# A two-layer network behind linear attention: the attention state kept compact, the fold phase in a new order, and transfers and GpSimd's sums spread

## The diff under test

- The state is kept as 128 x 4 x 64 instead of 128 x 4 x 128, without the zeros. Its product with the queries is eight matmuls of 64 rows by 64 columns of weights (quarters of the array) instead of four of 128 by 128; the heads are arranged anew on the host, and y lies in two banks. VectorE's state update is one instruction instead of two, and ScalarE's decay works on 64 columns instead of 128.
- The first four steps of the fold phase take one block of w_out2 for four rows each; nine matmuls on zeros (WARM_UP) stand ahead of them. The order of the unit splits, the decays and the x splits in the fold phase is new.
- At the second quad of a batch, the next chunk's keys and queries are loaded ahead of two stores. The first loads for the down projection are spread over four quads instead of two.
- ScalarE waits for the fold's stores one quad later. Ahead of the second layer the units' splits are placed anew, and GpSimd's sums of units 3 to 7 wait for a product of a quad each.

```diff
-FOLD_HALVES = [(row, 0) for row in range(4)] + [(row, 1) for row in range(4)]
-FOLD_HALVES += [(row, part) for row in range(4, J2) for part in range(2)]
+
+
+FOLD_STEPS = [[(row, jc) for row in range(4)] for jc in range(4)]
+FOLD_STEPS += [[(row, jc) for jc in range(4, J2)] for row in range(4)]
+FOLD_STEPS += [[(row, 4 * part + j) for j in range(4)] for row in range(4, J2) for part in range(2)]
 W3_SLOTS = 6
-FOLD_ORDER = [("w3", 0)] + [("w_out2", j) for j in range(4)] + [("w3", n) for n in (1, 2, 3)]
+WARM_UP = 9
+FOLD_ORDER = [(kind, n) for n in range(4) for kind in ("w3", "w_out2")]
 FOLD_ORDER += [("w_out2", j) for j in range(4, J2)] + [("w3", n) for n in range(4, 2 * J2)]
 FOLD_NO = {key: n for n, key in enumerate(FOLD_ORDER)}
-ROW_DONE_AT = {FOLD_HALVES.index((row, 1)): row for row in range(J2)}
+ROW_DONE_AT = {4 + row if row < 4 else 2 * row + 1: row for row in range(J2)}
...
-        state = sb("state", Z + 23552, [P, PAIRS, CHUNK])
+        state = sb("state", Z + 23552, [P, PAIRS, HD])
...
+        def head_of(a, r):
+
+            return 4 * r + 2 * (a // 2) + out_place(a, r)
+
+        def out_place(a, r):
+
+            return (a + r) % 2
+
+        def y_of(a, r):
+
+            o = out_place(a, r)
+            return ps[HD * o:HD * o + HD, Y + r, a // 2 * CHUNK:(a // 2 + 1) * CHUNK]
+
+        def kv_of(a, r):
+            return ps[HD * r:HD * r + HD, KV, 2 * CHUNK + a * HD:2 * CHUNK + (a + 1) * HD]
...
-                    row, part = FOLD_HALVES[j]
-                    sp.dma_start(w3_raw[:, w3_at(j), LO, :], w3_d[row, part]
+                    sp.dma_start(w3_raw[:, w3_at(j), LO, :], w3_d[j]
                                  ).then_inc(w3_loaded[j % W3_SLOTS], 16)
...
                     if b > 0 and q == 1:
                         store_g(C21, n - 2)
                         store_g(C11, n - 1)
+                        if more:
+                            load_k_cols(chunk + 1)
+                            load_q(chunk + 1)
                         store_g(C22, n - 1)
                     if n > 0:
                         store_g(C12, n - 1)
                     store_g(C11, n)
-                    if more and 1 <= q < CPB:
+                    if more and (1 if b == 0 else 2) <= q < CPB:
                         load_k_cols(chunk + 1)
                         load_q(chunk + 1)
                     if n > 0:
@@ -490,10 +512,10 @@
                     if more and 1 <= q < CPB:
                         load_kv(chunk + 1)
                     store_g(C22, n)
-                if n == LAST - 5:
-                    load_raw(B11, 0)
-                if n == LAST - 4:
-                    load_raw(B21, 0)
+                if LAST - 5 <= n < LAST - 1:
+
+                    place = n - (LAST - 5)
+                    load_raw((B11, B21)[place // 2], 0, range(2 * (place % 2), 2 * (place % 2) + 2))
...
-                y, kv = ps[:, Y, :], ps[:, KV, :]
                 if in_batch > 1:
                     pe.wait_ge(state_decayed, (CPB - 2) * (n // CPB) + in_batch - 1)
+
+                heads = [(a, (a + i) % 2) for a in range(PAIRS) for i in range(2)]
                 if in_batch > 0:
-                    for a in range(PAIRS):
-                        nc.tensor.matmul(y[:, a * P:(a + 1) * P], state[:, a, :],
-                                         q_cols[:, parity, a * P:(a + 1) * P],
-                                         start=(a == 0), stop=False, skip_group_check=True)
+                    for a, r in heads:
+                        rows = slice(HD * r, HD * r + HD)
+                        nc.tensor.matmul(y_of(a, r), state[rows, a, :], q_cols[rows, parity, a * P:(a + 1) * P],
+                                         start=(a < 2), stop=False, skip_group_check=True)
                 if in_batch < CPB - 1:
-                    for a in range(PAIRS):
-                        for h in range(2):
-                            head = slice(a * P + h * HD, a * P + h * HD + HD)
-                            nc.tensor.matmul(kv[HD * h:HD * h + HD, head], kv_rows(n)[:, 0, head], kv_rows(n)[:, 1, head],
-                                             start=(a == 0), stop=True, skip_group_check=True)
-                for a in range(PAIRS):
-                    for h in range(2):
-                        last = nc.tensor.matmul(y[HD * h:HD * h + HD, a * P:(a + 1) * P],
-                                                kv_rows(n)[:, 1, (2 * a + h) * HD:(2 * a + h + 1) * HD],
-                                                probs[:, h, a, :], start=(in_batch == 0 and a == 0), stop=True,
-                                                skip_group_check=True)
+                    for a, r in heads:
+                        head = slice(head_of(a, r) * HD, (head_of(a, r) + 1) * HD)
+                        nc.tensor.matmul(kv_of(a, r), kv_rows(n)[:, 0, head], kv_rows(n)[:, 1, head],
+                                         start=(in_batch == 0 and a == 0), stop=True, skip_group_check=True)
+                for a, r in heads:
+                    head = slice(head_of(a, r) * HD, (head_of(a, r) + 1) * HD)
+                    first = in_batch == 0 and (a, r) in ((0, 0), (1, 0))
+                    last = nc.tensor.matmul(y_of(a, r), kv_rows(n)[:, 1, head], probs[:, r, a, :],
+                                            start=first, stop=True, skip_group_check=True)
                 last.then_inc(attn_done, 1)
...
             def fold(n):
-                row, part = FOLD_HALVES[n]
                 slot = w3_at(n)
-                if row >= 4 and part == 0:
-                    pe.wait_ge(fold_copied, row - 3)
                 pe.wait_ge(fold_lo, FOLD_NO["w3", n] + 1)
-                for j in range(4):
-                    jc = 4 * part + j
-                    if n in (0, 4):
+                for j, (row, jc) in enumerate(FOLD_STEPS[n]):
+                    if row >= 4 and jc == 0:
+                        pe.wait_ge(fold_copied, row - 3)
+                    if n < 4 and j == 0 or n == 4:
...
+            pe.wait_ge(zeroed, 1)
+            for _ in range(WARM_UP):
+                nc.tensor.matmul(ps[:, Y, 0:CHUNK], probs[:, 0, 0, :], probs[:, 0, 1, :], start=True, stop=True)
+            for n in range(len(FOLD_STEPS)):
                 fold(n)
...
-            for k in range(len(FOLD_HALVES)):
-                if k % 2 == 0 and 0 <= k // 2 - 2 < CPB:
-                    decay_state(k // 2 - 2)
-                if k + W3_SLOTS < len(FOLD_HALVES):
+            for k in range(len(FOLD_STEPS)):
+                if k % 2 and 0 <= k // 2 - 1 < CPB:
+                    decay_state(k // 2 - 1)
+                if k + W3_SLOTS < len(FOLD_STEPS):
                     fold_piece(FOLD_NO["w3", k + W3_SLOTS])
+                if k == len(FOLD_STEPS) - 1:
+                    x_high(6, 0)
+                    x_high(5, 0)
                 if k in ROW_DONE_AT:
                     store_fold(ROW_DONE_AT[k])
-                if k in (5, 7, 9, 10, 11, 12):
-                    unit_high((5, 7, 9, 10, 11, 12).index(k))
-                if k == 9:
-                    x_high(1, 0)
-                    x_high(2, 0)
+                if k in (5, 7, 9, 11, 12, 13):
+                    unit_high((5, 7, 9, 11, 12, 13).index(k))
+                if k in (9, 11):
+                    x_high(1 if k == 9 else 2, 0)
 
             act.wait_ge(zeroed, 1)
-            x_high(6, 0)
             snap(C11, 0)
-            for p in PREP[3:]:
+            for p in PREP[4:]:
                 x_high(p, 0)
-
-            act.wait_ge(fold_stored[0], 16 * J2 // 2)
-            act.wait_ge(fold_stored[1], 16 * J2 // 2)
...
+                if n == 0:
+
+                    act.wait_ge(fold_stored[0], 16 * J2 // 2)
+                    act.wait_ge(fold_stored[1], 16 * J2 // 2)
...
+                if x_no == 4 * len(DOWN) - 4:
+                    unit_high(UP2_UNIT)
             x1_high(1, 0)
             unit_high(UP2_UNIT + 1)
-            for p in (2, 6, 5, 7):
+            for p in (2, 6, 5):
                 x1_high(p, 0)
             down_post(dn, len(DOWN) - 1, x1_stored)
             snap2(C11, 0)
-            unit_high(UP2_UNIT + 2)
+            x1_high(7, 0)
             for n in range(LAST + 1):
                 b, q = divmod(n, QUADS)
                 leaving = b < BATCH - 1 and q == QUADS - 1
@@ -1078,8 +1104,8 @@
                     x1_high(6, b + 1)
                 if n < LAST:
                     snap2(C11, n + 1)
-                if n < 5:
-                    unit_high(UP2_UNIT + 3 + n)
+                if n < 6:
+                    unit_high(UP2_UNIT + 2 + n)
...
+                elif unit == UP2_UNIT + 2:
+                    pool.wait_ge(dn.used, 4 * len(DOWN))
+                elif UP2_UNIT + 2 < unit < DOWN2_UNIT:
+
+                    pool.wait_ge(up2_done[1], unit - UP2_UNIT - 1)
                 unit_sums(unit)
...
-                    for h in range(2):
```

(86 more changed lines are left out.)

## The program it belongs to

```python
# retention: batch 4, 8 heads, 768 positions, head size 64
for t in range(S):
    state = gamma * state + einsum('bhd,bhe->bhde', k[:, :, t], v[:, :, t])
    y[:, :, t] = scale * einsum('bhd,bhde->bhe', q[:, :, t], state)
x = y.transpose(0, 2, 1, 3).reshape(3072, 512)
# first layer, d_ff 2048
h = x @ w_in
g = where(h >= 1, h, where(h <= -1, 0, (h + 1) ** 2 / 4))
x = g @ w_out
# second layer, d_ff 1024
a, b = x @ w1, x @ w2
out = ((a * b) @ w3) @ w_out2
```

## Baseline

| | before |
|---|---|
| median of 3 runs | 1008.38 us |
| lowest, highest | 1003.98, 1008.71 us |
| the profiled execution's own time | 1005.1 us |
| its span in the profile | 1003.3 us |
| PE (TensorE matmul) busy | 963.0 us, 96% |
| DVE (VectorE) busy | 740.6 us, 74% |
| ACT (ScalarE) busy | 523.1 us, 52% |
| POOL (GpSimd) busy | 142.5 us, 14% |
| mean granted TensorE clock | 0.988 of full speed |

### Its profile

One profiled execution on the slowest core, in us unless ns is written; L12 is line 12 of the kernel. 1 busy time (PEld: TensorE's weight loads), 2 busy tenths in 40 slices (PEclk: granted clock), 3 DMA queues, 4 the chain that ended last, 5 costly groups with the idle time before them and its releaser, 6 DMA issues.

```text
span 1003.3 us, 16068 instructions
## 1 busy us (share of the span) xinstructions
PE 963.0 (96%) x6144; PEld 930.4 (93%) x6144; DVE 740.6 (74%) x1031; ACT 523.1 (52%) x836; POOL 142.5 (14%) x140
## 2 busy tenths in 40 slices
PE   7979999999999999999999999699999999999998
PEld 6757999899899989999999999699999999999998
DVE  5587888768867878997959678966546464698774
ACT  4444677766856879664444444443314141454453
POOL 1552200000011045000000010940000002200000
PEclk9989999999999999999999999899999999999999
DMA  9643553553554366426262434242221114544331
GB/s 326 215 165 113 156 165 104 187 176 128 163 171 148 124 232 230 157 79 236 79 221 79 164 126 149 95 154 84 76 95 64 48 56 139 181 165 144 133 139 74
DMA packets 78637, 144.00 MB, mean 144 GB/s; under 512 B 7520, under 2 KB 47200, under 8 KB 78560
## 3 DMA queue, kind: packets, MB, share of 16 engines
q1 hardware_dynamic: 76896, 140.87, 41.8%
q10 hardware_dynamic: 1664, 2.10, 0.6%
HBM read 90.51 MB, written 52.43 MB: 142 GB/s over the span
## 4 chain that ended last, share of the span: by engine, by line
PE 77%; DVE 12%; DMA 5%; ACT 3%; issue 2%; SPq 1%; ACTq 0%; DVEq 0%
PE ps L640 38%; PE ps L706 30%; PE ps L628 3%; PE ps L584 2%; PE ps L600 2%; DVE x_parts L1304 2%; DMA q_cols<-in_chunks 2%; PE ps L611 2%; DVE weights L1186 2%; DVE g_buf L1271 1%; DMA w_raw<-in_w 1%; DVE raw L1287 1%; DVE u_buf L1268 1%; PE ps L607 1%; DVE probs L1200 1%
## 5 line engine op out<-in xcount | busy, mean ns | idle before, releaser
L640 PE MATMUL ps<-x_parts,weights 128*128 128x384 f32 x2688 | 482.8, 338 | 15.4 <-ACT p_buf L950 4.8
L640 PEld LDWEIGHTS ps<-x_parts,weights 128*128 128x128 f32 x2688 | 467.3, 189 | 24.6 <-issue 9.1
L706 PE MATMUL ps<-x_parts,weights 128*128 128x384 f32 x2016 | 351.6, 335 | 2.3 <-DVE x_parts L1304 1.2
L706 PEld LDWEIGHTS ps<-x_parts,weights 128*128 128x128 f32 x2016 | 350.4, 188 | 3.5 <-DVE x_parts L1304 1.9
L905 ACT CAST x_parts<-raw 128x768 fp32r<-128x768 f32 x168 | 139.6, 837 | 166.4 <-PE ps L706 138.9
L1304 DVE TENSOR_TENSOR x_parts<-raw,x_parts 128x768 fp32r<-128x768 f32 x168 | 162.1, 968 | 61.1 <-ACT x_parts L905 60.8
L950 ACT COPY p_buf<-ps 128x384 f32<-128x384 f32 x96 | 46.2, 481 | 143.4 <-PE ps L640 104.8
L1365 DVE TENSOR_TENSOR p_buf<-ps,p_buf 128x384 f32<-128x384 f32 x96 | 53.3, 555 | 82.9 <-PE ps L640 81.8
L1287 DVE TENSOR_TENSOR raw<-raw 128x768 f32<-128x768 f32 x96 | 92.0, 960 | 0.8
L1126 POOL TENSOR_TENSOR raw_regions<-raw_regions 128x256 f32<-128x256 f32 x25 | 25.2, 1008 | 470.5 <-DMA raw_regions<-in_w_up 229.9
L876 ACT ACTIVATE u_buf<-g_buf,half 128x384 f32<-128x384 f32 x96 | 58.3, 615 | 48.7 <-DVE g_buf L1257 34.8
(11 more groups left out here) (72 smaller groups left out, 727.4 us busy)
## 6 DMA issues: line engine op xcount, KB each, us to landing
raw<-g_scratch SPq DMA_DIRECT2D x64, 384.0 KB, 5.2
g_scratch<-g_buf SPq DMA_DIRECT2D x96, 192.0 KB, 1.9
k_rows<-in_chunks SPq DMA_DIRECT2D x24, 512.0 KB, 5.0
p_scratch<-p_buf SPq DMA_DIRECT2D x64, 192.0 KB, 1.9
raw<-p_scratch SPq DMA_DIRECT2D x32, 384.0 KB, 5.2
raw_regions<-in_w_up SPq DMA_DIRECT2D x14, 512.0 KB, 4.2
k_cols<-in_chunks SPq DMA_DIRECT2D x24, 256.0 KB, 4.1
q_cols<-in_chunks SPq DMA_DIRECT2D x24, 256.0 KB, 4.3
```

Source lines behind the costliest of these rows:

```text
L640: last = nc.tensor.matmul(ps[:, bank, 0:TB], weights[:, region, op, w, kc * P:(kc + 1) * P], x_parts[:, slot, x, kc * TB:(kc + 1) * TB], s ...
L706: last = nc.tensor.matmul(ps[:, lo + mp, 0:TB], weights[:, region, op, w, mp * P:(mp + 1) * P], x_parts[:, slot, x, jj * TB:(jj + 1) * TB] ...
```

## Timing with the edit

Change in run time: -3.5%.

The changed kernel takes 972.26 us (median of 4 runs, 970.48 to 972.62) against 1007.5 us before (median of 4): the ratio is 0.9647, 95% interval 0.9622 to 0.9671, so 35 us or 3.5% faster, below the lower end of the predicted range (981).

The account below looks back on a forecast made before the run. PE, busy for 96% of the span, was taken as the bound; 9 + 4 + 3 + 3 + 1 = 20 us of savings, less 1 or 2 for new waits, gave 990 us, between 981 and 1001.

Parts of the forecast that it names:

- The fold phase: Opening phase before the first up projection: shorter mask wait, quicker first steps and fewer slow matmuls, 9 us in all.
- the right wait: Fold phase: PE's 6.49 us wait for the mask of one chunk's scores; about 6 us expected to go.
- slow matmuls behind gaps: Fold phase: slower matmuls after PE's waits, given no figure of their own but bringing the phase to 9 us.
- The warm-up and the new first steps: Start of the fold phase: first 36 matmuls quicker than 11.11 us, giving 1 to 2 us if loads keep up.
- Quarter matmuls: State's product in 20 chunks: up to 10 us if quarters run more than two at a time, otherwise nothing; 4 taken.
- The fear that quarters would run one by one: State's product: 16 records of about 0.14 us instead of 8, costing 1.1 us in each of 20 chunks.
- The waits for queries: PE's waits for q_cols, 4.1 us in total, mostly go: 3 us.
- Ahead of the second layer: PE's waits of 3.01 and 4.61 us for splits standing behind whole units; new placing gives 3 us.
- The spread loads at the end of the first up projection: Loads spread at the end of the first up projection give about 1 us.
- New waits: Allowance for waits the change itself creates, place not named: 1 or 2 us left from the 20 us sum.
- The other side: Strongest contrary case: quarter matmuls do not overlap and the fold phase only moves its wait, 1015 us; slower given 0.03.

## Looking back

### Why the prediction was wrong

The main cause of the measured 35 us is that TensorE waits less: between the two traces its matmul time fell by 10 us and its idle time by 22.7 us (40.3 to 17.6). The fold phase gave the most: it became 14.9 us shorter (87.99 to 73.07 us). With only the splits of the weights and of x put back to their old steps in VectorE's and ScalarE's order, 11.2 us of that came back, and the kernel took 984.2 us instead of 972.3. The direction was right, and most of the mechanisms named. The step that failed was the sizing of the terms: the three largest gains, in the fold phase, by the quarter matmuls and ahead of the second layer, were all counted too small, at 9, 4 and 3 us against 14.9, 6.6 and 8.4 (2 us of quarter matmuls stand both in the 14.9 and in the 6.6).

- **The fold phase, counted at 9 us, gave 14.9.** The prediction named the right wait, 6.49 us for the mask of one chunk's scores, and took 6 us for it, with 1 to 2 us for the first steps and the rest for slow matmuls behind gaps. It said that the mask stood behind two units' splits; the trace has one ahead of it, with the x sums and two x splits, and the next behind it (69.23 us). What it counted came about as it was sized: by the two traces the first steps gave 2.0 us, the long wait 6.2 and the slow matmuls behind it 1.7. What it left out was the rest: 1.7 us by a wait of 1.92 us for the state at the second chunk, now 0.48, and the low clock behind it; 1.7 us by the masks of the third and fourth chunk, with waits of 0.55 and 0.78 us that are gone; and 2 us of quarter matmuls. With the splits alone put back, those two chunks waited 1.72 and 1.92 us, beside a long wait of 5.37 us, and the granted clock after that was 0.72 of full speed over 12 us. So VectorE's order held several chunks, and more so once TensorE came to them earlier.
- **GpSimd's part in the fold phase stays open.** By durations elsewhere in the traces, VectorE's seven rows from 57.4 us to the long-awaited mask, 10.9 us in all, would take about 6.3 without GpSimd beside them; this is an estimate, and GpSimd's sums were never moved alone there.
- **The warm-up and the new first steps, 1 to 2 us.** The first 36 matmuls went from 11.11 to 8.42 us. But without the nine warm-up matmuls (the 36 then take 9.84 us) the kernel took 973.0 us, and the first product of the up projection started at 73.05 instead of 73.07 us. The warm-up does nothing for the end.
- **Quarter matmuls, counted at 4 us of 0 to 10, give about 6.6 us of TensorE time.** The product of the state takes 0.59 us instead of 0.98 in each of 20 chunks, 0.39 us less. In the fifteen chunks of the up projection 0.31 us of that is left (10.87 instead of 11.18 us from chunk to chunk), as the product starts 0.10 us later behind the full-array matmuls ahead of it. 16 records of a quarter in 0.59 us, against 8 of the whole array in 0.98, is more than two at a time. The fear that quarters would run one by one was unfounded. The Trainium skill, in TensorEngine Tiling (Array Packing), Available Configurations, lists four tiles of 64x64 and says under Key Properties that tiles operate independently; this trace agrees, with 0.59 against 0.98 us. With the compact state alone, though, the kernel gained only 5.6 us, and the long wait stayed at 5.3 us.
- **The waits for queries, counted at 3 us, were worth 2.8.** With the old orders of the loads in the changed kernel its attention stretch took 2.8 us more. This term was also tied to the one before: the compact state alone made these waits grow from 4.1 to 6.8 us, so that the earlier loads secure what the quarters gain.
- **Ahead of the second layer, counted at 3 us, gave 8.4.** The prediction saw the waits of 3.01 and 4.61 us and believed in less than half of them. It gave no term to the clock behind them: the next 24 matmuls took 6.6 us, at a granted clock of 0.64, where 24 at full clock take 4.4. It took the place of the splits as the whole cause and did not count GpSimd: its sums ran beside VectorE's splits and made them slow, 1.47 us for 128x768 instead of 0.95 and 2.56 us for a unit instead of 2.02. With the sums spread by waits and the old places, the second up projection took 6.1 us more; with the new places and GpSimd free to run ahead, 3.8 us more. Both were needed for the whole.
- **The spread loads at the end of the first up projection, counted at 1 us, gave nothing.** That stretch was 71.9 us without the spread and 71.8 with it. It is 2.2 us shorter than before (74.0), but not by these loads: with the compact state alone, all orders as before, it already took 72.6 us. Why is open. Two waits at the start of the same projection, 0.88 and 0.67 us, have become one of 0.26; no run tried that alone.
- **New waits, counted at 1 or 2 us,** came: the first down projection is 1.7 us longer, with waits for its split operands of 2.5 us instead of 1.2. With the loads in their old order it is as long (237.9 us), and with the old places ahead of the second layer too (237.6), so neither is the cause, which stays open.

The other side, 1015 us by quarters that do not overlap, did not come about; two quarter matmuls and more do run at once. Its figure did not follow from its own terms either: 1.1 us in each of 20 chunks is 22 us on top of 1008, and the other gains that it left in place come to 7 to 9 us, which ends nearer 1022.

### What to carry to other kernels

The wait that is seen on the busiest engine can understate what a late producer costs. Here the long wait of 6.5 us had 1.7 us of slow matmuls behind it and three smaller waits ahead of it, and putting the splits back cost 11.2 us; so price the stretch and not the one wait. Where the busiest engine waits for a shared engine, put what it waits for next ahead of long splits that are needed later. Where GpSimd's sums beside VectorE's splits hold up the busiest engine, as ahead of the second layer here (3.8 us), let them wait for progress marks of the consumer instead of running ahead. After making matmuls shorter look at once at which loads have become the last to arrive: here the waits for queries grew by 2.7 us.

### What the runs showed of the hardware

- VectorE and GpSimd slow each other. With GpSimd's sums running, VectorE's 128x768 subtraction took 1.48 us instead of 0.95, and GpSimd's 128x256 took 1.45 us instead of 0.74. The Trainium skill, in SBUF — State Buffer, SBUF: two separate sides, says that the two share a port pair which one instruction holds at a time, and that a VectorE instruction with two SBUF inputs takes part in this against a GpSimd one that reads SBUF; the trace agrees as to who is slowed. Masks and adds that read PSUM kept their length (0.55 us for 128x384 in both).
- At the start TensorE is slow although the row of the granted clock reads 1.00: the weight loads of the warm-up took 333 ns in the median and those of the fold matmuls behind them 188 ns. Without the warm-up most of the first fold matmuls' weight loads took 188 ns as well, some 333, and the difference was used up 73 us into the kernel.
- Quarter-array matmuls of 64x64 with 128 columns were followed by half-array ones (128x64) without an idle time that the trace shows. Behind full-array matmuls of the up projection their start came 0.10 us later than that of a full-array product in the same place (4.37 instead of 4.27 us after the start of the 24 matmuls ahead).
